# Two pairs of heads taken out of the attention-only part and into the woven part of a fused attention and two-MLP kernel

### Which function is being tuned?

```python
def reference(...):
    # per head: a = softmax(causal(q k^T / 8)); local = a v
    # mem_out = phi(q) M_prev / (phi(q) z_prev + 1e-6); g = sigmoid(beta)
    x = g * mem_out + (1 - g) * local       # (4, 8, 576, 64) -> (2304, 512)
    x = silu(x @ w_in) @ w_out              # 512 -> 2048 -> 512
    h = x @ w2_in                           # 512 -> 1024
    solu = h * softmax(h)
    return layer_norm(solu) * g_ln @ w2_out # 1024 -> 512
```

### What was edited?

The tables lose their rows for the fifth and sixth pair (numbers 4 and 5), so that these take the nine-step pattern of the pairs behind them, from step 991 and 1000. `WOVEN_FROM` stays 991, and the pairs from number 6 on keep their steps. `FIRST` is 991 instead of 1002: the first chunk's 32 units stand in 46 steps (14 without a unit) instead of 35 (3 without). The other tables (`MAX_AT`, `EXPS_AT`, `SUMS_AT`, `NORMS_AT`, `HIGHS_AT`, `LOWS_AT`, `HALVES_AT`, `ADDS_AT`, `V_*`, `PHI_*`) lose the same two rows, and the place of an early split for the last tokens keeps its step, 1107.

```diff
-FIRST = 1002
-LASTSTEP = FIRST + STEPS * (NP - BATCH) + 2 * STEPS
+FIRST = 991
+LASTSTEP = FIRST + STEPS * (NP - BATCH) + 3 * STEPS
...
-WOVEN_FROM = FIRST - 11
-SCORES_AT = steps([[0, 9, 99, 128], [164, 193, 211, 308], [349, 384, 408, 446], [505, 570, 594, 629], [677, 743, 799,
-                     862], [961, 999, 1003, 1005]], [-1, 1, 3, 5])
+WOVEN_FROM = 991
+SCORES_AT = steps([[0, 9, 99, 128], [164, 193, 211, 308], [349, 384, 408, 446], [505, 570, 594, 629]], [-1, 1, 3, 5])
...
-                     528, 534, 555, 579, 587, 609, 619, 639], [686, 696, 718, 728, 752, 760, 777, 788, 847], [852,
-                     871, 889, 904, 920, 943, 951, 1003, 1004], [1005, 1005, 1006, 1007, 1008, 1008, 1009, 1012,
-                     1013]], [5, 5, 6, 7, 8, 8, 9, 12, 13])
+        528, 534, 555, 579, 587, 609, 619, 639], [686, 696, 718, 728, 752, 760, 777, 788, 847]], [5, 5, 6, 7, 8, 8, 9,
+        12, 13])
...
-PARTS_AT = steps([[276, 295, 326, 344], [460, 479, 544, 565], [644, 664, 707, 738], [814, 834, 878, 899], [980, 1004,
-                     1005, 1005], [1010, 1013, 1014, 1014]], [10, 13, 14, 14])
+PARTS_AT = steps([[276, 295, 326, 344], [460, 479, 544, 565], [644, 664, 707, 738], [814, 834, 878, 899]], [10, 13,
+        14, 14])
...
-Q_HIGH_AT = steps([[], [98], [210], [464], [520], [692]], [-9])
-Q_LOW_AT = steps([[], [110], [231], [484], [541], [700]], [-6])
-K_HIGH_AT = steps([[], [111], [202], [358], [485], [669]], [-5])
-K_LOW_AT = steps([[], [156], [274], [451], [509], [680]], [-4])
+Q_HIGH_AT = steps([[], [98], [210], [464]], [-9])
+Q_LOW_AT = steps([[], [110], [231], [484]], [-6])
+K_HIGH_AT = steps([[], [111], [202], [358]], [-5])
+K_LOW_AT = steps([[], [156], [274], [451]], [-4])
...
-CHUNK_STARTS = [WOVEN_FROM + STEPS * BATCH * c + after for c, after in enumerate((11, 10, 10, 10))]
-IDLE = ((18, 28, 30), (11, 20, 29, 31), (2, 10, 18, 30))
+CHUNK_STARTS = [WOVEN_FROM + STEPS * BATCH * c + after for c, after in enumerate((0, 10, 10, 10))]
+IDLE = ((10, 13, 16, 19, 22, 25, 27, 29, 32, 34, 37, 39, 41, 43), (11, 20, 29, 31), (2, 10, 18, 30))
...
-                if s == LASTSTEP - 21:
+                if s == CHUNK_STARTS[NC] - 2:
```

More of the change, by code:

```diff
@@ L64, in steps @@
     return at
-WOVEN_FROM = FIRST - 11
-SCORES_AT = steps([[0, 9, 99, 128], [164, 193, 211, 308], [349, 384, 408, 446], [505, 570, 594, 629], [677, 743, 799,
-                     862], [961, 999, 1003, 1005]], [-1, 1, 3, 5])
-MAX_AT = steps([[79, 94, 115, 140], [181, 210, 236, 323], [367, 398, 420, 469], [534, 589, 613, 640], [693, 758, 820,
-                     884], [978, 1002, 1004, 1006]], [0, 2, 4, 6])
-EXPS_AT = steps([[88, 108, 117, 127, 135, 157, 164, 175, 182], [194, 237, 258, 267, 286, 338, 345, 365, 377], [397,
[3 rows of a table removed]
@@ L79 @@
-SUMS_AT = steps([[107, 137, 152, 189], [207, 282, 297, 386], [410, 440, 466, 542], [562, 625, 652, 706], [721, 802,
-                     852, 948], [1002, 1004, 1006, 1008]], [2, 4, 6, 8])
+WOVEN_FROM = 991
+SCORES_AT = steps([[0, 9, 99, 128], [164, 193, 211, 308], [349, 384, 408, 446], [505, 570, 594, 629]], [-1, 1, 3, 5])
+MAX_AT = steps([[79, 94, 115, 140], [181, 210, 236, 323], [367, 398, 420, 469], [534, 589, 613, 640]], [0, 2, 4, 6])
+EXPS_AT = steps([[88, 108, 117, 127, 135, 157, 164, 175, 182], [194, 237, 258, 267, 286, 338, 345, 365, 377], [397,
+        417, 426, 442, 456, 491, 498, 528, 534], [544, 605, 614, 630, 638, 656, 663, 675, 681]], [1, 2, 2, 4, 4, 7, 7,
+        7, 8])
@@ L81 @@
+SUMS_AT = steps([[107, 137, 152, 189], [207, 282, 297, 386], [410, 440, 466, 542], [562, 625, 652, 706]], [2, 4, 6,
+        8])
 NORMS_AT = steps([[126, 162, 170, 178, 185, 202, 208, 213, 218], [223, 287, 295, 303, 309, 391, 397, 403, 408], [423,
[3 rows of a table removed]
+        444, 457, 470, 477, 556, 562, 568, 573], [577, 641, 648, 656, 663, 716, 722, 728, 732]], [2, 4, 4, 6, 6, 8, 8,
+        8, 8])
 TURNS_AT = steps([[136, 158, 173, 183, 203, 231, 239, 260, 270], [316, 337, 358, 368, 393, 401, 421, 436, 454], [495,
[3 rows of a table removed]
+        528, 534, 555, 579, 587, 609, 619, 639], [686, 696, 718, 728, 752, 760, 777, 788, 847]], [5, 5, 6, 7, 8, 8, 9,
+        12, 13])
@@ L89 @@
 HIGHS_AT = steps([[151, 171, 188, 204, 217, 247, 252, 275, 282], [332, 353, 371, 383, 407, 412, 436, 450, 472], [509,
[3 rows of a table removed]
+        540, 554, 570, 595, 600, 624, 646, 652], [699, 706, 735, 741, 763, 775, 798, 804, 857]], [5, 5, 6, 7, 8, 8, 9,
+        12, 13])
 LOWS_AT = steps([[163, 177, 195, 223, 230, 254, 259, 286, 293], [343, 362, 379, 391, 414, 430, 443, 459, 481], [517,
[3 rows of a table removed]
-PARTS_AT = steps([[276, 295, 326, 344], [460, 479, 544, 565], [644, 664, 707, 738], [814, 834, 878, 899], [980, 1004,
-                     1005, 1005], [1010, 1013, 1014, 1014]], [10, 13, 14, 14])
@@ L112 @@
-PHI_NORM_AT = steps([[125], [301], [490], [550], [791], [1002]], [2])
-PHI_LAST_AT = steps([[138], [316], [508], [586], [804], [1003]], [3])
+        546, 565, 578, 602, 608, 631, 655, 662], [709, 717, 744, 751, 770, 781, 806, 813, 866]], [5, 5, 6, 7, 8, 8, 9,
+        12, 13])
+PARTS_AT = steps([[276, 295, 326, 344], [460, 479, 544, 565], [644, 664, 707, 738], [814, 834, 878, 899]], [10, 13,
+        14, 14])
+HALVES_AT = steps([[302, 313, 357, 361], [505, 516, 560, 577], [670, 687, 755, 759], [848, 852, 892, 911]], [11, 14,
+        15, 15])
@@ new lines @@
+ADDS_AT = steps([[312, 318, 375, 435], [524, 529, 573, 585], [688, 701, 776, 787], [855, 861, 901, 919]], [11, 14, 15,
+        15])
+Q_HIGH_AT = steps([[], [98], [210], [464]], [-9])
+Q_LOW_AT = steps([[], [110], [231], [484]], [-6])
+K_HIGH_AT = steps([[], [111], [202], [358]], [-5])
+K_LOW_AT = steps([[], [156], [274], [451]], [-4])
+V_HIGH_AT = steps([[143], [294], [389], [581]], [6])
+V_LOW_AT = steps([[192, 252], [335, 361], [412, 431], [604, 672]], [10, 10])
+PHI_EXP_AT = steps([[71], [222], [317], [476]], [-4])
@@ L117 @@
+PHI_SUM_AT = steps([[87], [246], [335], [501]], [-3])
+PHI_Z_AT = steps([[96], [262], [345], [526]], [-2])
+PHI_NORM_AT = steps([[125], [301], [490], [550]], [2])
+PHI_LAST_AT = steps([[138], [316], [508], [586]], [3])
 SCORES_FIRST = (0, 5)
```

### What did one profiled run look like?

One profiled execution on the slowest core, in us unless ns is written; L12 is line 12 of the kernel. 1 busy time (PEld: TensorE's weight loads), 2 busy tenths in 40 slices (PEclk: granted clock), 3 DMA queues, 4 the chain that ended last, 5 costly groups with the idle time before them and its releaser, 6 DMA issues.

```text
span 827.2 us, 12894 instructions
## 1 busy us (share of the span) xinstructions
PE 799.7 (97%) x4466; PEld 682.2 (82%) x4466; DVE 536.9 (65%) x1016; ACT 436.6 (53%) x953; POOL 439.8 (53%) x455
## 2 busy tenths in 40 slices
PE   5888899999999999999999999999999999999998
PEld 3666788888888888878888889999999888888886
DVE  6889685786965857777675342144439677766673
ACT  5889676665655646656555234325135444444431
POOL 6898477767754546456454314173535545545510
PEclk8889999999999999999999999999999999999999
DMA  6622348668575455364543458333300000000001
GB/s 162 176 80 63 107 163 284 201 213 270 174 255 186 136 186 171 108 205 146 170 144 128 153 156 314 130 123 132 119 22 0 26 26 27 22 17 26 26 13 51
DMA packets 68431, 105.71 MB, mean 128 GB/s; under 512 B 29072, under 2 KB 40336, under 8 KB 68240
## 3 DMA queue, kind: packets, MB, share of 16 engines
q1 hardware_dynamic: 68064, 104.85, 38.7%
q10 hardware_dynamic: 304, 0.05, 0.0%
HBM read 83.38 MB, written 21.50 MB: 127 GB/s over the span
## 4 chain that ended last, share of the span: by engine, by line
PE 87%; DVE 7%; POOL 2%; ACT 1%; issue 1%; SPq 1%; DMA 1%; POOLq 0%; DVEq 0%; ACTq 0%
PE banks L1577 23%; PE banks L1589 22%; PE banks L1732 11%; PE banks L1659 10%; PE banks L1553 6%; PE banks L1526 5%; PE banks L1477 4%; PE banks L1719 2%; DVE pt_lo L1212 2%; PE banks L1483 1%; PE banks L1543 1%; DVE neg_max L1194 1%; POOL prob L740 1%; DMA q_raw<-in_q_t 1%; DVE phi L1161 1%
## 5 line engine op out<-in xcount | busy, mean ns | idle before, releaser
L1589 PE MATMUL banks<-g_hi,wr 128*128 128x512 f32 (+1 forms) x640 | 196.0, 375 | 0.4 <-POOL g_lo L758 0.4
L1589 PEld LDWEIGHTS banks<-g_hi,wr 128*128 128x128 f32 x640 | 118.5, 188 | 15.2 <-POOL g_lo L758 0.8
L1577 PE MATMUL banks<-xc_hi,wr 128*128 128x512 f32 x384 | 130.6, 401 | 0.0
L740 POOL TENSOR_SCALAR prob<-prob,inv_sum,gate_all 128x576 f32<-128x576 f32 (+2 forms) x144 | 106.4, 749 | 40.5 <-DVE inv_sum L1205 40.4
L758 POOL TENSOR_TENSOR g_lo<-gu,g_hi 128x512 fp32r<-128x512 f32 x48 | 63.6, 1326 | 117.5 <-ACT g_hi L936 117.4
L1589 PE MATMUL banks<-g_lo,wr 128*128 128x512 f32 (+1 forms) x320 | 117.6, 367 | 0.0
L894 ACT ACTIVATE pt_hi<-banks 128x512 fp32r<-128x512 f32 x144 | 71.6, 519 | 50.5 <-PE banks L1526 49.0
L1212 DVE TENSOR_TENSOR pt_lo<-banks,pt_hi 128x512 fp32r<-128x512 f32 x144 | 81.7, 585 | 8.0 <-ACT pt_hi L894 7.0
L887 ACT ACTIVATE prob<-banks,neg_max 128x576 f32<-128x576 f32 (+2 forms) x144 | 78.1, 549 | 14.0 <-DVE neg_max L1194 10.3
L1577 PEld LDWEIGHTS banks<-xc_hi,wr 128*128 128x128 f32 x384 | 72.2, 188 | 14.2
L1526 PE MATMUL banks<-ident,prob 128*128 128x128 f32 x400 | 65.4, 287 | 10.7 <-DVE pt_lo L1212 7.2
(11 more groups left out here) (146 smaller groups left out, 1878.5 us busy)
## 6 DMA issues: line engine op xcount, KB each, us to landing
wr<-split_w SPq DMA_DIRECT2D x96, 512.0 KB, 3.5
split_w<-wr SPq DMA_DIRECT2D x32, 512.0 KB, 4.6
k_raw<-in_k_t SPq DMA_DIRECT2D x16, 288.0 KB, 3.1
out<-o SPq DMA_DIRECT2D x18, 256.0 KB, 2.0
q_raw<-in_q_t SPq DMA_DIRECT2D x16, 256.0 KB, 2.8
vm_raw<-in_v_main SPq DMA_DIRECT2D x16, 256.0 KB, 3.4
wr_raw<-in_w_in SPq DMA_DIRECT2D x16, 256.0 KB, 4.0
wr_raw<-in_w_out SPq DMA_DIRECT2D x16, 256.0 KB, 4.0
```

Source lines behind the costliest of these rows:

```text
L740: pool.tensor_scalar(pr, pr, inv_sum[i % 2][:, columns(t, h)], gate, ALU.mult, ALU.mult).then_inc(prob_done, 1)
L1577: mm = pe.matmul(out_bank, w[:, a, k], x[:, k], start=(i == 0), stop=(i == 3 * KC - 1))
L1589: mm = pe.matmul(out_bank, w[:, a, k], g, start=(i == 0), stop=(i == 11))
```

### What were the times without the change?

| | before |
|---|---|
| time of three runs, us | 829.32 (827.06 to 830.76) |
| the profiled execution's own time, us | 829.01 |
| its span in the trace, us | 827.2 |
| TensorE busy, us (share) | 799.7 (97%) |
| VectorE busy, us (share) | 536.9 (65%) |
| ScalarE busy, us (share) | 436.6 (53%) |
| GpSimd busy, us (share) | 439.8 (53%) |
| chain that ended last: PE, DVE, POOL | 87%, 7%, 2% |

### What did the forecast say?

TensorE was taken to bound the kernel from the first MLP unit on, with VectorE closing the chain ahead. A start 16 us earlier, less 9.5 us moved work and 2 us new waits, gave 824.8 us, range 819 to 832 us.

### Faster or slower?

The kernel now needs 3.3% more time.

The change makes the kernel slower: 854.8 us (853.3 to 861.13) against 828.4 us, ratio 1.033, 95% interval 1.027 to 1.039. The forecast was 824.8 us. The profiled execution took 856.12 us, its span is 854.3 us.

A forecast was written before the change was run, and what follows sets the result against it.

The forecast's parts named there:

- The first unit starts near 81 us, 16 us earlier: Front of the kernel: first MLP unit moves from 97.01 to near 81 us; 16 less 9.5 leaves 6.5 us gained.
- 9.5 us of moved work: Most of the fifth pair and two score tiles of the sixth, moved behind the first unit: estimated 9.5 us of TensorE.
- VectorE's time in the chain: Ahead of the first unit, VectorE loses about 8 of 16 us between 72 and 88 us; x ready near 78 us.
- I take 2 us of new waits: First chunk: 22 units beside four pairs in its last 36 steps give VectorE less cover, costing 2 us.
- The stronger way to end slower: First chunk: eleven added unitless steps expose 1 us each, first unit near 83 us; about 836 us; slower overall 0.19.
- The chance of 0.19 for slower: Whole kernel: chance given to ending slower, beside 0.45 for faster by over 0.5% and 0.36 for within 0.5%.

### Why was the prediction wrong?

The kernel took 854.8 us where 824.8 us was forecast: 3.3% slower than the kernel before, and outside the range of 819 to 832 us.

**The main cause: the first chunk's units and empty steps lost their phase with the pairs' pattern.** Between the first unit and the second chunk TensorE does an estimated 9.6 us of moved work, waits 16.0 us more, and loses an estimated 9.0 us in matmuls at the lower clock (18.05 us busy at 0.50); with about 2.5 us that are not assigned that is 37 us, against 9.9 us by which the chunk starts earlier. Most waits come from the order within the engines' lists. Call a step's place its position in the nine-step pattern of a pair. At place 1, scores wait for an exponential and value products for the low part of V; both stand behind the SiLU steps of an H unit ahead (tanh, product, two splits, 0.61 + 0.70 + 0.64 + 1.27 us). Before, all such steps came behind B units, which have no SiLU. With 14 empty steps in 46 the H units drift there, and some of these steps have no unit of their own as cover: the waits at place 1 come to 10.2 us, all but 0.7 of them behind H units. Another 6.2 us fall at place 8 behind an empty place 7, where transposes wait for the normalisation and its copies; that needs no H unit ahead. Putting only two empty steps of the old kernel's second chunk at place 1 behind H units cost 15.6 us, with the same waits of 2.8 and 1.4 us at each. Moving the 14 empty steps of the changed kernel away from places 1, 7 and 8 gave 10 us back, and splitting V one step earlier 5 us more: 15 of the 26 us by which the changed kernel is slower.

**"The first unit starts near 81 us, 16 us earlier; less 9.5 us of moved work leaves 6.5 us."** The moved work was sized well (9.6 us), the start was not. x of the fourth pair was split at about 82.7 us in place of 78, and the fifth pair's k and first scores took until 87.07 us, 4.4 us in place of 3. The first unit came 9.94 us earlier, which pays for the moved work and nothing else. The step that failed: VectorE's time in the chain was taken as removable one for one, 8 of 16 us. (In the trace VectorE holds that chain from 72.27 to 86.9 us, 14.6 us.) From 72 us to the split of x VectorE was busy 12.79 of 13.35 us before and 7.28 of 10.67 us after: 5.5 us of its work went, and the split came 2.7 us earlier. The stretch before, then after (length, PE, PEld, DVE, ACT, POOL busy, granted clock, DMA share, GB/s):

```profile
72.00:85.35 13.35, 11.02 (x90) 8.41 (x87) 12.79 (x26) 12.03 (x28) 12.17 (x12) 1.00 0.41 113
```
```profile
72.00:82.67 10.67, 6.37 (x46) 5.27 (x46) 7.28 (x15) 5.68 (x13) 0.00 (x0) 0.89 0.00 0
```

With the other pairs' work gone, the chain that ended last runs through the fourth pair's own steps one after another, on TensorE, ScalarE and VectorE in turn.

**"I take 2 us of new waits" in the first chunk.** This term was mis-sized most: 16.0 us of waits, and an estimated 9.0 us of clock, of which 7.3 us behind the waits and 1.8 us in the first unit. The reason given, that VectorE at 17.49 of 20 us has less cover, named the wrong thing for most of it. VectorE's share in the chunk fell from 77% to 68%, and in the old kernel with two empty steps moved GpSimd was idle for 5.4 us just ahead of one such wait. What counted was which pieces share a step with an empty place and which unit stands ahead, and that can be read from the tables.

**The stronger way to end slower, "eleven added steps without a unit expose the softmax chain by 1 us each", about 836 us.** The direction was right and the shape wrong. In the changed kernel, empty steps at places 2 to 5 showed no wait, an empty place 7 showed 1.0 to 2.4 us, and an empty place 1 showed 4.0 to 4.2 us behind an H unit and 0.7 us behind a B unit. Nothing was set aside for the clock.

**The chance of 0.19 for slower** was too small: the forecast rested on the front, where the gain was small, and treated the chunk as filled because the chunks before it had been.

The moved pairs themselves do not slow the chunk. With the pairs moved and the units left in their old steps, the first chunk took 132.5 us, as before, and the 20 us lost (848.1 us) lay ahead of it, where the moved pieces ran without cover.

Open: with the empty steps moved and V split earlier the kernel still took 839.6 us. In its profiled execution the first unit starts 10.1 us earlier, which pays for the moved work alone; 6.1 us more of waits than before, mostly of transposes, 2.0 us of lower clock in the first unit and 1.5 us that are not assigned remain. Whether thinner cover, 22 units beside four pairs, causes these waits was not tested, and which arrangement of 32 units in 46 steps would be free of them was not tried.

### What carries over to other kernels?

When two streams are woven by numbered steps, look at which unit stands ahead of each piece in every engine's list, and at the phase between the two rhythms; a change of spacing changes both, and busy shares do not show it. Price work taken out of an uncovered stretch by the chain that is left bare there, and not by what the busiest engine loses. Where TensorE was the bound, a wait cost its own length here and, behind some of them, slower matmuls as well.

### What did the runs show of the hardware that was not expected?

The granted clock made some of the waits much dearer. In the changed kernel TensorE worked 2.21 of the 5 us from 122 us on, at a clock of 1.00, and 3.55 of the next 5 us, in which the clock averaged 0.62; from 128.15 to 134.98 us it was 0.50, with TensorE busy 5.82 us of them. In the old kernel with two empty steps moved, 8.5 us of waits came with 15.6 us of lost time. With all 14 empty steps moved, the clock stayed at 1.00 behind a single wait of 1.95 us and fell behind others of 1.91 and 1.83 us, so the length of a wait alone did not decide. With V split earlier as well, it stayed at 1.00 behind every wait, of up to 1.8 us. Where only attention pieces ran, between 85 and 116.4 us with the two pairs moved alone, it averaged 0.55, near the lower of its two levels (1.2 of 2.4 GHz).

The Trainium skill, "TensorE: Matmul & The Clock Gate", Part 1, states that the gate knows only these two levels and that the lower one is the default, which activity lifts; the trace agrees on the levels, with 0.50 from 128.15 to 134.98 us of the changed kernel and 1.00 in the full stretches, and the values between as means over both.
